# A late wait for the spare rows, and another order of work at the last expert tile of an MoE kernel

### Which function is being tuned?

```python
x = attn_out.transpose(0, 2, 1, 3).reshape(4608, 512)
expert_idx = np.argmax(logits, axis=1)
for e in range(8):                         # w1: 512 x 1024, w2: 1024 x 512
    mask = expert_idx == e
    h = np.maximum(x[mask] @ w1[e], 0.0)
    out[mask] = gate_w[mask, None] * (h @ w2[e])
g = out @ w_gate                           # 512 x 1536
silu = g * (1.0 / (1.0 + np.exp(-g)))
val = out @ w_val
return silu * val @ w_out                  # 1536 x 512
```

### What does the change do?

ScalarE waits for the spare rows in turn 30 and no longer in turn 1. In `finish`, ScalarE copies the first pair of turned tiles ahead of the store of the rows of the tile before; VectorE makes the low parts of the second pair ahead of the sums of the third. The last second product has a semaphore of its own, `last_l2`; the copy of its rows waits for that, and so do the loads of the second and third weight units, which waited for the third `xo_low`. GpSimd scales the second group only after the first unit of products.

```diff
@@ sync @@
             load_w(0, 0)
-            sp.wait_ge(xo_l, HALF[0])
+            sp.wait_ge(last_l2, 1)
             load_w(0, 1)
             load_w(0, 2)
@@ gpsimd, group_rows @@
                 pool.wait_ge(gat_s, 16 * OFF[g + 1])
+                if g == 1:
+                    pool.wait_ge(prod, 7)
                 for pr, tiles in pairs:
                     scale(pr, tiles)
@@ scalar, tile @@
-                if fixed(t, 1):
+                if fixed(t, 30):
                     act.wait_ge(spare_s, 16)
@@ scalar, finish @@
-                store_rows(t - 1, 1 - par)
                 act.wait_ge(w_low, HC * E)
...
                 act.wait_ge(l2_ps, t - 1)
-                for i in range(2):
-                    for k in range(2):
-                        turned_copy(i, k, 4 * i + k)
+                for k in range(2):
+                    turned_copy(0, k, k)
+                store_rows(t - 1, 1 - par)
+                for k in range(2):
+                    turned_copy(1, k, 4 + k)
                 for i in range(2):
                     xo_high(0, i)
@@ tensor @@
-            def second(t, par, before, expert, half_way=None):
+            def second(t, par, before, expert, done, half_way=None):
...
-                m.then_inc(l2_ps, 1)
+                m.then_inc(done, 1)
...
-                    second(t, (r + 1) % 2, before, last)
+                    second(t, (r + 1) % 2, before, last, l2_ps)
...
-                second(t, par, (E - 1) % 2, E - 1, between_halves)
+                second(t, par, (E - 1) % 2, E - 1, last_l2, between_halves)
@@ vector @@
-            def copy_rows(t, par):
+            def copy_rows(t, par, last=False):
...
-                dve.wait_ge(l2_ps, t)
+                if last:
+                    dve.wait_ge(last_l2, 1)
+                else:
+                    dve.wait_ge(l2_ps, t)
@@ vector, finish @@
                 x_sums(0)
                 x_sums(1)
                 xo_low(0, 0)
+                xo_low(0, 1)
                 x_sums(2)
-                xo_low(0, 1)
-                copy_rows(t, par)
+                copy_rows(t, par, True)
                 xo_low(0, 2)
```

More of the change, by code:

```diff
@@ L285, in build @@
         l2_ps, my_sb = sem("l2_ps"), sem("my_sb")
+        last_l2 = sem("last_l2")
         ys_s = [sem(f"ys_s{i}") for i in range(2)]
```

### What does the profiler show before the change?

The page is one execution under the profiler, slowest core; times in us unless marked ns, Lnnn a source line. Parts: engine busy times, 40 slices in busy tenths (PEclk is TensorE's granted clock), DMA queues, the critical chain, the costliest instruction groups (busy, mean ns, idle before and its releaser), DMA issues.

```text
span 1466.5 us, 24827 instructions
## 1 busy us (share of the span) xinstructions
PE 1424.6 (97%) x7950; PEld 1283.1 (87%) x7951; DVE 735.0 (50%) x1343; ACT 526.5 (36%) x932; POOL 347.1 (24%) x426
## 2 busy tenths in 40 slices
PE   8999989999999999998999999999999999999997
PEld 8888877888888888878998999899889989998996
DVE  3777744334585563435554554455445544553451
ACT  5555413224464452432233322422332233223322
POOL 3333232332323352351000600150034004100101
PEclk9999899999999999998999999999999999999999
DMA  5665687445686665427745784486647574746774
GB/s 116 144 160 141 215 188 134 141 139 168 224 289 235 229 225 192 159 61 261 272 154 201 266 306 164 166 294 247 225 148 293 195 259 164 293 155 255 260 288 149
DMA packets 118837, 299.75 MB, mean 204 GB/s; under 512 B 53448, under 2 KB 65224, under 8 KB 109520
## 3 DMA queue, kind: packets, MB, share of 16 engines
q1 hardware_dynamic: 93920, 223.16, 45.1%
q0 software_dynamic: 19488, 65.59, 13.2%
q10 hardware_dynamic: 5328, 9.70, 2.1%
HBM read 240.70 MB, written 57.71 MB: 203 GB/s over the span
## 4 chain that ended last, share of the span: by engine, by line
PE 88%; DVE 3%; ACT 3%; DMA 2%; issue 2%; POOL 1%; ACTq 0%; SPq 0%; DVEq 0%; POOLq 0%
PE banks L1069 49%; PE banks L1370 33%; PE banks L1287 2%; DMA ys<-ident 2%; PE banks L1276 1%; PE banks L1340 1%; DMA wst<-wsp 1%; PE banks L1131 1%; POOL prob L629 1%; ACT w_hi L931 1%; ACT prob L883 1%; PE banks L1116 1%; PE banks L1190 0%; PE banks L1169 0%; DVE xo_lo L1750 0%
## 5 line engine op out<-in xcount | busy, mean ns | idle before, releaser
L1370 PE MATMUL banks<-xo_hi,wst 128*128 128x384 f32 (+1 forms) x2016 | 490.3, 327 | 10.3 <-DVE xo_lo L1750 9.7
L1370 PEld LDWEIGHTS banks<-xo_hi,wst 128*128 128x128 f32 x2016 | 357.7, 189 | 11.3 <-issue 10.0
L1370 PE MATMUL banks<-xo_lo,wst 128*128 128x384 f32 (+1 forms) x1008 | 329.2, 327 | 0.0
L1069 PE MATMUL banks<-ost,ht_hi 128*128 128x512 f32 x816 | 252.7, 391 | 0.0
L1370 PEld LDWEIGHTS banks<-xo_lo,wst 128*128 128x128 f32 x1008 | 190.6, 189 | 0.2
L764 POOL DMA_INDIRECT out<-orow,tok_c x34 | 33.6, 989 | 628.0 <-ACT orow L1016 621.9
L1069 PEld LDWEIGHTS banks<-ost,ht_hi 128*128 128x128 f32 x816 | 152.1, 188 | 30.6
L1069 PE MATMUL banks<-ost,ht_lo 128*128 128x512 f32 x408 | 159.0, 390 | 0.0
L1769 DVE TENSOR_TENSOR ht_lo<-hall,ht_hi 128x768 fp32r<-128x768 f32 (+1 forms) x72 | 66.2, 919 | 143.0 <-ACT ht_hi L1033 142.8
L1069 PE MATMUL banks<-w_hi,hid_hi 128*128 (+1 forms) x296 | 116.5, 394 | 4.6 <-DVE hid_lo L1697 4.6
L1033 ACT ACTIVATE ht_hi<-hall 128x768 fp32r<-128x768 f32 (+1 forms) x72 | 58.2, 808 | 164.0 <-PE banks L1069 164.0
(11 more groups left out here) (217 smaller groups left out, 2152.3 us busy)
## 6 DMA issues: line engine op xcount, KB each, us to landing
wst<-wsp SPq DMA_DIRECT2D x72, 1792.0 KB, 7.7
ost<-osp SPq DMA_DIRECT2D x72, 512.0 KB, 4.3
raw_a<-in_moe_w SPq DMA_DIRECT2D x48, 256.0 KB, 5.5
raw_b<-in_moe_w SPq DMA_DIRECT2D x48, 256.0 KB, 6.3
wsp<-pre_h POOLq DMA_DIRECT2D x24, 448.0 KB
wsp<-pre POOLq DMA_DIRECT2D x24, 448.0 KB, 3.7
ys<-yrow ACTq DMA_DIRECT2D x37, 256.0 KB, 3.1
x_in<-in_x SPq DMA_DIRECT2D x32, 256.0 KB, 4.5
```

The costliest lines, as they stand in the source:

```text
L1069: return pe.matmul(o, lhs, rhs, start=start, stop=stop)
L1370: m = pe.matmul(bank[s0 + to][:, 0:n], wst[c % 3][:, kt, h, wop, :], x_[:, xop_, kt, 0:n], start=start and kt == 0 and h == 0 and x_ is xo_hi,
```

### What were the times without the change?

| what | value |
|---|---|
| time, median of 3 (lowest, highest) | 1466.13 us (1460.12, 1467.47) |
| the profiled execution: its time, its span | 1468.0 us, 1466.5 us |
| TensorE busy | 1424.6 us (97%) |
| VectorE, ScalarE, GpSimd busy | 735.0, 526.5, 347.1 us |
| TensorE idle from 198 to 222 us, and granted clock from 222.24 to 230.18 us | 4.5 us, 0.70 |
| TensorE busy, and granted clock, from 656.3 to 666.2 us | 0.25 us, 0.71 |
| granted clock from 666.2 to 676 us | 0.77 |
| four sums on VectorE for the first pair, for the third pair | 652.45 to 654.00, 659.01 to 661.58 us |
| GpSimd's six gate products of the second group | 658.65 to 667.19 us |
| last second product on TensorE | ends at 656.5 us |

### Faster or slower?

New time over old: 0.9977, so close to no change.

The changed kernel takes 1460.55 us (median of 20 runs, 1457.6 to 1464.94) beside 1462.89 us of the kernel before (20 runs, 1459.63 to 1468.18). The ratio is 0.9977 with a 95% interval of 0.9968 to 0.9986, so it is faster by 3.4 us (2.0 to 4.7). The two medians by themselves lie 2.3 us apart; here the ratio with its interval is used, for every run. The profiled execution took 1461.32 us, with a span of 1459.8 us.

A forecast was written before the change was run, and what follows sets the result against it. TensorE, busy 97% of the span, was taken to bound the kernel, so shorter waits come off nearly one for one: 7.0 + 2.3 = 9.3 us off 1466.1 gives 1456.8; predicted 1457.0 us, range 1452.5 to 1461.5.

The forecast's parts named there:

- 7.0 us at the second turn of the expert stage: Second expert turn: moving the spare-rows wait removes TensorE's 4.6 us pause and 2.5 us of low clock behind it.
- 2.3 us at the last expert tile: Before the first feed-forward product: reordered copies, sums and low parts end at about 663.9 us instead of 666.1.
- pause plus slow products: Second expert turn: TensorE stands 4.6 us for the spare rows, then 24 products take 7.94 us instead of 5.5.
- The prediction's way to the other side: Early turns: ScalarE waits at prepared weights and row stores instead; about 4 us remain, giving 1462 us; no separate chance given.
- the case that had 0.30: Whole kernel: time within 0.5% of the kernel before, chance 0.30.
- The order of the steps: Last expert tile: third pair's sums follow the second low parts (1.92 us), then third high parts (1.7), third low parts (1.94).
- The sums of the third pair: Last expert tile: without GpSimd beside them they should take 1.55 us, not 2.6.
- The first copy of the turned tiles: Before the feed-forward stage: copied ahead of the store, not at 651.33 us, perhaps 1.7 us sooner.
- The earlier loads of the second and third weight units: Feed-forward stage: earlier weight loads save nothing, since no product waited for them.
- The low clock behind the pause: Start of the feed-forward stage: the pause shrinks to about 7.5 us, so the low clock behind it stays.

### Why the prediction held in its range and was wrong in its sum

**Main cause.** The prediction gave 1457.0 us (1452.5 to 1461.5), from 7.0 us at the second turn of the expert stage and 2.3 us at the last expert tile, 9.3 in all. Measured were 1460.55 us and a gain of 3.4 us (2.0 to 4.7). The term that failed is the 7.0 us: the moved wait for the spare rows is usually worth about 1.7 us. The 7.0 us were read from the one profile of the kernel before, and that was an unusually long execution: it took 1468.0 us where the median of 20 runs is 1462.89. In it the transfer of the spare rows landed 22.1 us after its issue; in three other executions with the early wait the landing took 17.3, 17.4 and 18.4 us. A table of all profiles shows what that does (us; turn 1 to turn 5 is measured from ScalarE's first copy of the hidden rows in one to that in the other, the handover from the start of the last tile's first 48 products to the first product of the feed-forward stage):

| kernel | landing after issue | turn 1 to turn 5 | handover |
|---|---|---|---|
| before, first profile | 22.1 | 56.52 | 29.58 |
| before, second profile | 17.4 | 51.08 | 29.58 |
| before, third profile | 18.4 | 49.97 | 29.59 |
| whole change with the early wait put back | 17.3 | 51.10 | 27.95 |
| before with the transfer made twice | 22.2 (the second) | 57.08 | 29.59 |
| before with only the wait moved | 19.9 | 49.04 | 29.58 |
| whole change, two profiles | 18.2, 17.0 | 49.04, 49.13 | 27.95, 27.95 |

Without the early wait the stretch takes 49.0 to 49.1 us at landings from 17.0 to 19.9 us. With it, it takes 0.9 to 2.1 us more at a usual landing and 7.5 to 8.0 us more at a late one. So by the traces the moved wait is usually worth about 1.7 us (the mean of three executions with the early wait) and the handover 1.6 us, together 3.3 us, beside the 3.4 us (2.0 to 4.7) of the 20 runs. The times of the parts agree with this but don't show it by themselves: with only the wait moved the gain was 0.7 us (from 0.6 lost to 2.0 won), and with everything but the moved wait 1.9 us (0 to 3.7).

**Why 4 to 5 us of landing make 5 to 7 us of time.** The landing of 22.1 us came 4.7 and 3.7 us later than those of the two other profiles of the same kernel, and turn 1 to turn 5 took 5.4 and 6.6 us more. After turn 1, ScalarE waits for the spare rows while TensorE has its first products of turn 2 to do. Those end between 217.0 and 217.7 us in the kernel before, and from the landing to the second products it takes another 1.6 us for the high and low parts of the hidden rows. A landing at 215 or 216 us is therefore hidden but for up to 0.7 us; one at 220.6 us makes a pause of 4.6 us, and behind it TensorE runs at the lower of its two levels for the first ten products or so (granted clock 0.58 from 222 to 228 us), which cost 2.5 us more. When the landing was made late, by the same transfer done twice, both came back (a pause of 5.1 us, a granted clock of 0.52) and the kernel took 1469.47 us beside 1462.84. The step "pause plus slow products" was thus right as a mechanism, and wrong as a usual price.

**A cost that the prediction did not see.** In two of the three usual executions with the early wait, the price was paid elsewhere. ScalarE split the first prepared feed-forward weights 2.2 to 2.4 us late; their store (12.1 and 12.3 us from issue to landing) landed late; ScalarE and VectorE waited for it, and TensorE paused 1.3 to 1.6 us at 243 us. The late split alone does not make this pause: in the third usual execution ScalarE split them later still (16.4 us after turn 1's copy, where 15.4 to 15.7 us led to the pause), but the store landed about 9.3 us after its issue, and TensorE did not pause there. With the wait moved, ScalarE still waits 1.6 to 2.0 us for this store in the second profile of the change and in the run with only the wait moved, but TensorE does not. The prediction's way to the other side was that the change would bring such a wait and so shrink the gain to 4 us. The number came near, but not for that reason: no such pause of TensorE was seen with the wait moved.

**The baseline.** 1466.13 us was the median of three runs; over 20 runs it is 1462.89. The predicted time, 1457.0, was formed from the former. With the measured middle and the usual terms, 1462.9 - 3.3 = 1459.6 us. The range held 1460.55 us, by 0.95 us, and that is in part luck, since two errors stood against each other: the time before was taken 3.2 us too high, and the gain of 9.3 us was 5.9 us too large. The same 9.3 us taken off 1462.9 give 1453.6 us, and the range moved down by the same 3.2 us (1449.3 to 1458.3) would not have held the result. The chance of 0.68 went to over 0.5% faster; the gain is 0.23%, the case that had 0.30.

**The handover was predicted at 2.3 us and gave 1.63 us**, the same in all three profiles that have the change there. The order of the steps came as foreseen, but the start did not, and the sum was misadded. The sums of the third pair do take 1.54 us (654.43 to 655.97) and not 2.57, with GpSimd's gate products out of the way (no run moved these alone), and the copy of the rows and the second low parts no longer stand before the third low parts. The first copy of the turned tiles was forecast 1.7 us sooner; it is 0.6 us sooner. It starts 2.74 us after the high parts of the hidden rows in the profile after (643.37 to 646.11) and 3.32 us after them before (648.01 to 651.33). The chain of waits of the changed kernel shows why, in ScalarE's sequencer (ACTq):

```profile
643.37 0.04 ACT hid_hi L961
...
644.33 0.04 ACTq L350
...
645.20 0.28 ACTq L356
...
645.51 0.15 ACTq L356
...
645.82 0.04 ACTq L996
...
646.11 0.10 ACT xop L980
```

L347 to L358 are the branches over turns that this input doesn't need, and the choice of the bank's parity. ScalarE goes through them from 643.8 to 645.8 us before it reaches the first instruction of `finish`. Before, the wait for the last rows, up to 650.53 us, covered most of that. The rest of the chain gained more than was written down. The forecast's own steps, from a first copy at 649.6 us (low parts of the first pair until 656.1 us, of the second until 658.0, sums until 659.6, high parts until 661.3, low parts until 663.2), end 2.8 us and not 2.3 us before the 666.1 us of the kernel before. With a start 1.1 us later than forecast, 1.7 us are left, beside the 1.63 measured.

**What was right.** The earlier loads of the second and third weight units saved little or nothing: the first 504 feed-forward products took 89.54, 89.54 and 89.75 us in the three profiles with the earlier loads, and 89.50 to 90.26 us in the five without (0.25 us more on average). The low clock behind the pause stayed: 0.79 from 659.91 to 669.70 us after, 0.77 from 666.2 to 676 us before. What was won early stayed won until the end: the kernel with only the wait moved began its first feed-forward product 3.1 us sooner than the kernel before in its second profile, and ended 3.3 us sooner.

**What stays open.** Why the transfer landed 4 to 5 us later in one execution of the kernel before was not tried. How rare such executions are is only suggested by the times: of 65 timed runs with the early wait (53 of the kernel before, 12 of the change with the early wait put back) four took 1467.5 to 1469.6 us and the others at most 1466.1, while none of 38 without it took more than 1465.3 us, and the five with the transfer made twice took 1468.5 to 1471.9 us. If those four were late landings, they are one in sixteen; no trace of them shows it.

### What carries over to other kernels?

Look first at where the profiled execution stands among the timed runs. If it is one of the slowest (1468.0 us here, above all three timed runs that were known then, and 20 runs lie between 1459.6 and 1468.2), the largest pause in it may be the very reason, and its removal will not be worth its length in the usual run; a second profile costs less than a wrong sum. A wait on a transfer is worth only what reaches beyond the work that the limiting engine still has: here 9.5 us of ScalarE's waiting cost TensorE 2 us. And when an instruction is moved ahead of a wait, the branches and scalar loads in front of it, which the wait had covered, may become its start: here 2.0 us of them left 0.6 us of the 1.7 that were hoped for.

### What did the runs show of the hardware?

- A landing that came 3.7 to 4.7 us later, across the end of the limiting engine's work, cost 5.4 to 6.6 us, because the granted clock fell in the pause: in the first profile it was 1.00 from 219 to 220 us and 0.50 from 221 to 222 us. The 24 products behind a pause of 4.6 or 5.1 us took 7.94 and 8.40 us, behind one of 0.7 us 5.71 us.
- The landing is not set by the transfer's bytes alone. In the first profile the DMA engines still had packets under way from 216 to 220 us and moved 1 GB/s (the DMA share counts the time that packets took, and passes 1 where several are under way); the transfers with elements of a few bytes (`rtab`, `gtab`), issued right behind the spare rows, fill that time as far as the list of transfers tells. The windows of that stretch (busy time of each engine, then granted clock, DMA share, GB/s):

```profile
212.00:216.00 4.00, 4.00 (x20) 3.31 (x19) 0.00 (x0) 0.00 (x0) 0.00 (x0) 1.00 0.91 44
216.00:220.00 4.00, 1.67 (x8) 1.05 (x6) 0.00 (x0) 0.00 (x0) 0.00 (x0) 1.00 1.67 1
```

Such a phase is no mark of the late landing: the second profile of the kernel before moved 2 and 1 GB/s from 215 to 217 us, at a DMA share of 2.04 and 1.82, and its spare rows landed at 215.2 us, near the start of the phase, not at 220.6 us. That the small packets delay the landing is only argued. The Trainium skill (DMA: Bandwidth & Descriptors, Issuing engines are not separate DMA queues) says that transfers run interleaved on the same 16 DMA engines, whichever engine issued them. No run here shows it: the spare rows and the small transfers were all issued by SyncE, and no run took the small ones away.

- TensorE's clock in the first turn of the expert stage differs from execution to execution of the same kernel: 24 products took 8.29 us in one profile of the changed kernel (granted clock 0.67) and 5.75 us in the other.
